# Linear attention into a routed and a dense MLP: other first loads, finer waits for weights, and a first expert tile that is found from one expert's ranks

**Profile.** The page is one execution under the profiler, slowest core; times in us unless marked ns, Lnnn a source line. Parts: engine busy times, 40 slices in busy tenths (PEclk is TensorE's granted clock), DMA queues, the critical chain, the costliest instruction groups (busy, mean ns, idle before and its releaser), DMA issues.

```text
span 825.2 us, 16731 instructions
## 1 busy us (share of the span) xinstructions
PE 796.1 (96%) x6392; PEld 717.8 (87%) x6392; DVE 357.3 (43%) x693; ACT 261.3 (32%) x525; POOL 302.1 (37%) x284
## 2 busy tenths in 40 slices
PE   6999999998999999999999999999999999999996
PEld 5898888987888887888888888999989999899994
DVE  4655679896544443444544544221212212122120
ACT  6697677752222234212222400111211112111111
POOL 4372344423777459815655682001010000100001
PEclk9999999999999999999999999999999999999998
DMA  5747255313582366333332620201010010100000
GB/s 142 228 124 223 85 155 155 104 54 116 200 267 108 128 221 225 128 128 115 128 128 115 230 66 14 65 27 44 22 52 14 27 51 13 51 0 13 27 1 38
DMA packets 54550, 83.12 MB, mean 101 GB/s; under 512 B 9104, under 2 KB 30864, under 8 KB 53712
## 3 DMA queue, kind: packets, MB, share of 16 engines
q1 hardware_dynamic: 39856, 39.25, 15.3%
q10 hardware_dynamic: 10464, 31.46, 10.5%
q0 software_dynamic: 4160, 11.43, 4.1%
HBM read 66.11 MB, written 16.01 MB: 100 GB/s over the span
## 4 chain that ended last, share of the span: by engine, by line
PE 83%; ACT 4%; DVE 4%; DMA 3%; POOL 3%; issue 2%; SPq 1%; POOLq 0%; ACTq 0%; DVEq 0%
PE up L774 9%; PE up L776 9%; PE up L775 9%; PE hp L719 5%; PE hp L720 5%; PE hp L721 5%; PE yp L743 5%; PE yp L741 5%; PE yp L742 5%; PE kv L577 3%; PE nd L629 3%; POOL w L431 2%; PE ht L729 2%; PE op L792 2%; PE op L790 2%; PE op L791 2%
## 5 line engine op out<-in xcount | busy, mean ns | idle before, releaser
L431 POOL TENSOR_TENSOR w<-raw,w 128x512 fp32r<-128x512 f32 x144 | 181.1, 1290 | 85.9 <-ACT w L906 85.7
L906 ACT CAST w<-raw 128x512 fp32r<-128x512 f32 x144 | 80.6, 619 | 192.9 <-DMA raw<-w 164.2
L518 POOL DMA_INDIRECT out<-os_,tag_s x18 | 17.5, 972 | 299.3 <-ACT os_ L1011 299.3
L774 PE MATMUL up<-yh,w 128*128 128x384 f32 x288 | 96.8, 336 | 0.9 <-DVE yl L1322 0.9
L776 PE MATMUL up<-yh,w 128*128 128x384 f32 x288 | 96.4, 335 | 0.0
L775 PE MATMUL up<-yl,w 128*128 128x384 f32 x288 | 96.3, 334 | 0.0
L1352 DVE TENSOR_TENSOR m<-up,m 128x384 f32<-128x384 f32 x36 | 20.1, 558 | 174.9 <-PE up L776 174.9
L996 ACT COPY m<-up 128x384 f32<-128x384 f32 x36 | 17.4, 482 | 210.3 <-PE up L776 210.3
L719 PE MATMUL hp<-w,xh 128*128 x200 | 80.7, 403 | 2.7 <-POOL w L431 1.9
L741 PE MATMUL yp<-w,hh 128*128 x200 | 80.4, 402 | 0.0
L720 PE MATMUL hp<-w,xl 128*128 x200 | 78.7, 393 | 0.0
(11 more groups left out here) (222 smaller groups left out, 1643.1 us busy)
## 6 DMA issues: line engine op xcount, KB each, us to landing
raw<-w ACTq DMA_DIRECT2D x24, 1024.0 KB, 6.9
raw<-w SPq DMA_DIRECT2D x8, 1024.0 KB, 7.1
ys<-yo SPq DMA_DIRECT2D x25, 256.0 KB, 4.0
raw<-wx ACTq DMA_DIRECT2D x6, 1024.0 KB, 6.2
kr<-kx SPq DMA_DIRECT2D x24, 192.0 KB, 3.7
vs<-v SPq DMA_DIRECT2D x24, 192.0 KB, 3.8
qr<-qx SPq DMA_DIRECT2D x18, 256.0 KB, 3.3
xd<-xo SPq DMA_DIRECT2D x18, 256.0 KB, 2.8
```

The lines of the kernel that those rows point to most:

```text
L431: nc.gpsimd.tensor_tensor(half(m, LO)[:, cols], fetched(m)[:, cols], half(m, HI)[:, cols], ALU.subtract).then_inc(w_low, 1)
L774: nc.tensor.matmul(into, up_weight(HI, fm, k, j), yh[odd][:, k, :], start=k == 0, stop=False)
L906: nc.scalar.copy(half(n, HI)[:, cols], fetched(n)[:, cols]).then_inc(w_hi, 1)
```

**Old kernel.**

- median of three runs: 824.9 us (823.48 to 825.64)
- profiled execution, its own time: 826.91 us
- its span: 825.2 us
- TensorE matmuls (PE) busy: 796.1 us, 96%
- VectorE (DVE) busy: 357.3 us, 43%
- GpSimd (POOL) busy: 302.1 us, 37%
- ScalarE (ACT) busy: 261.3 us, 32%
- mean granted clock of TensorE: 0.995 of full speed

**Task.**

```python
def phi(x):
    proj = np.einsum('bhsd,df->bhsf', x, w_phi)              # 4 x 8 heads, 576 tokens, 64 -> 128
    proj = proj - np.max(np.abs(proj), axis=-1, keepdims=True)
    return np.concatenate([np.exp(proj), np.exp(-proj)], axis=-1)
q_p, k_p = (phi(q), phi(k))
kv = np.einsum('bhsf,bhsd->bhfd', k_p, v)
z = np.sum(k_p, axis=2)
num = np.einsum('bhsf,bhfd->bhsd', q_p, kv)
den = np.einsum('bhsf,bhf->bhs', q_p, z)[..., None] + 1e-06
x = (num / den)                                              # rearranged to 2304 tokens x 512
...
expert_idx = np.argmax(xn @ en.T / tau, axis=1)              # 8 experts, xn and en of unit length
gate_w = probs[np.arange(N), expert_idx]
for e in range(E):
    mask = expert_idx == e
    if not mask.any():
        continue
    h = np.maximum(x[mask] @ w1[e], 0.0)                     # 512 -> 1024
    out[mask] = gate_w[mask, None] * (h @ w2[e])             # 1024 -> 512
...
h = np.maximum(np.maximum(x @ w1, x @ w2), x @ w3)           # 512 -> 768, three times
return (h @ w_out).astype(np.float32)
```

**Patch.**

- The projection weights are loaded on ScalarE's queue, once; ScalarE casts their high part. VectorE computes the low part of the first keys. The embedding is loaded ahead of the second keys.
- The first expert tile always belongs to expert 0. Its tokens are found from that expert's ranks alone, with two one-column matmuls for each token tile, and it is gathered by itself. Tiles 1 to 7 follow from the general inversion, which now stands after the transposition of tile 0.
- Each expert has at least one tile, and experts are taken in order 0 to 7, so the table of present experts goes.
- TensorE waits for weights by pairs of chunks in the up product and by halves in the down product; chunks of the first matrix are split in the order in which they are used.
- The first tile's x is transposed into two places and split in halves. The last token tile is normalised in two halves. There is less filler, and the row one-hots are spread over steps.

```diff
@@ sync: first loads @@
             load_k(0)
-            sp.dma_start(wbd[:, :], w_bd).then_inc(w_in, 16)
+            sp.dma_start(embd[:, :, :], emb_bd).then_inc(emb_in, 16)
             load_k(1)
-            sp.dma_start(embd[:, :, :], emb_bd).then_inc(emb_in, 16)
@@ scalar, vector: first operations @@
+            act.dma_start(wbd[:, :], w_bd).then_inc(w_in, 16)
+            act.wait_ge(w_in, 16)
+            nc.scalar.copy(wbh[:, :], wbd[:, :]).then_inc(wh_set, 1)
...
+            dve.wait_ge(k_in[0], 16)
+            dve.wait_ge(k_hi, 1)
+            nc.vector.tensor_tensor(kl[:, 0], kr[:, 0], kh[:, 0], ALU.subtract).then_inc(k_split, 1)
@@ order of the chunks @@
+        def piece(n, c):
+            if n < 2 * E and n % 2 == 0:
+                c = c % KD * 2 + c // KD
+            return slice(c * PC, (c + 1) * PC)
@@ gpsimd @@
+            pool.wait_ge(first_source, 1)
+            gather_tiles(0, 1)
             pool.wait_ge(source_set, 1)
-            gather_tiles(0, TA)
+            gather_tiles(1, TA)
@@ tensor: transition @@
+            def invert_first(first, end):
                 for t in range(first, end):
+                    rows = row_b[:, t, :] if t < RANKED[LAST][0] else zero_b[:, t - RANKED[LAST][0], :]
+                    for i in range(2):
+                        last = nc.tensor.matmul(pj[1][:, 0, 0:1], rows, til0_b[:, t, i:i + 1], start=t + i == 0,
+                                                stop=t + i == T)
...
-            keep_busy(9)
-            rank(len(RANKED) - 1)
+            pe.wait_ge(moved0, LAST)
+            pe.wait_ge(rows_set, RANKED[LAST][0])
+            invert_first(0, RANKED[LAST][0])
+            keep_busy(4)
+            rank_first()
+            keep_busy(4)
+            pe.wait_ge(moved0, LAST + 1)
+            invert_first(RANKED[LAST][0], T)
+            rank(LAST)
             pe.wait_ge(ke_copied, UNITS)
-            keep_busy(15)
-            invert(0)
...
-            keep_busy(20)
+            keep_busy(15)
             turn_tile(0)
-            keep_busy(6)
-            pe.wait_ge(order_set, 1)
+            invert(0)
@@ tensor: expert_up @@
-                pe.wait_ge(w_low, order * (2 * WC) + WC)
...
+                        if k % 2 == 0:
+                            pe.wait_ge(w_low, order * (2 * WC) + (n * KD + k + 2))
@@ tensor: expert_down @@
-                pe.wait_ge(w_low, order * (2 * WC) + 2 * WC)
...
+                    if k % (KF // 2) == 0:
+                        pe.wait_ge(w_low, order * (2 * WC) + (WC + k + KF // 2))
@@ vector: the first tile's indices @@
+            def source_first():
...
+                nc.vector.tensor_tensor(hot_b[:, tt, 0], lz[:, :, 0], gs[:, 2, tt], ALU.is_equal).then_inc(hot0_set, 1)
+                dve.wait_ge(hot0_set, 1)
+                move_first(tt, hot_b[:, tt, 0], n)
+                dve.wait_ge(ranked0, 1)
+                then(nc.vector.tensor_copy(zero_r[:, :], strided(rk[:, first * E:first * E + 1], (E, n))))
+                for i in range(n):
+                    one = nc.vector.tensor_scalar(zero_b[:, i, :], c_row[:, :], zero_r[:, i:i + 1], None, ALU.is_equal)
+                one.then_inc(moved0, 1)
...
+                dve.wait_ge(first_inverted, 1)
+                nc.vector.tensor_copy(source[:, 0:1], pj[1][:, 0, 0:1]).then_inc(first_source, 1)
```

More of the change, by code:

```diff
@@ L64, in program @@
     RANKED = [(0, 6), (6, 12), (12, 15), (15, 18)]
+    LAST = len(RANKED) - 1
     KP = KSTEPS // 2
@@ L149, in program @@
                 rowf = a("rowf", [P, T])
+                zero_r = a("zero_r", [P, 3])
+                zero_b = a("zero_b", [P, 3, P], BF16)
+                til0_b = a("til0_b", [P, T, 2], BF16)
                 sq = a("sq", [P, D])
@@ L208, in half, with turned_x @@
             return w_last[:, level, :] if n == LATE else w[:, n % SLOTS, level, :]
+        def turned_x(t, k, end=None):
+            part = slice(k, end) if end else k
+            return yp[:, :].rearrange("p (k n) -> p k n", n=P)[:, part, :] if t == 0 and k >= KD // 2 else xp[:, part, :]
+        def piece(n, c):
+            if n < 2 * E and n % 2 == 0:
+                c = c % KD * 2 + c // KD
+            return slice(c * PC, (c + 1) * PC)
         def fetched(n):
@@ L247, in program @@
             yt = a("yt", [P, KD, P])
-        w_in, wh_in, emb_in, tau_in, ident_set, consts_set, pads_set, ones_set = (
-            sem(n) for n in ("w_in", "wh_in", "emb_in", "tau_in", "ident_set", "consts_set", "pads_set", "ones_set"))
+        w_in, wh_set, emb_in, tau_in, ident_set, consts_set, pads_set, ones_set = (
+            sem(n) for n in ("w_in", "wh_set", "emb_in", "tau_in", "ident_set", "consts_set", "pads_set", "ones_set"))
         w_lo, emb_sq, emb_sums, emb_norm, scale_set = (
@@ L271, in program @@
                              "onehots_set"))
-        inverted, source_set = (sem(n) for n in ("inverted", "source_set"))
+        inverted, source_set, hot0_set, ranked0, moved0, rows_set, first_inverted, first_source = (
+            sem(n) for n in ("inverted", "source_set", "hot0_set", "ranked0", "moved0", "rows_set", "first_inverted", "first_source"))
         slot_free = sem("slot_free")
@@ L632, in numerate, with ranks_of @@
                 last.then_inc(numerated, 1)
+            def ranks_of(r, experts):
+                first, end = RANKED[r]
+                n = experts.stop - experts.start
+                for t in range(first, end):
+                    later = hot_b[:, t, experts].unsqueeze(1).to_broadcast([P, T - t, n])
+                    nc.tensor.matmul(rk[:, (t + 1) * E:(T + 1) * E].rearrange("p (t e) -> p t e", e=E)[:, :, experts],
+                                     one_b[:, :], later, start=t == 0, stop=False, skip_group_check=True)
+                return nc.tensor.matmul(rk[:, first * E:end * E].rearrange("p (t e) -> p t e", e=E)[:, :, experts],
+                                        tri_b[:, :], hot_b[:, first:end, experts], start=False, stop=end == T,
+                                        skip_group_check=True)
             def rank(r):
@@ L639, in rank, with rank_first @@
                     pe.wait_ge(rank_read, r)
-                first, end = RANKED[r]
-                for t in range(first, end):
[L642 to L647, removed]
+                ranks_of(r, slice(1 if r == LAST else 0, E)).then_inc(ranked, 1)
+            def rank_first():
+                pe.wait_ge(hot0_set, 1)
+                pe.wait_ge(rank_read, LAST)
+                ranks_of(LAST, slice(0, 1)).then_inc(ranked0, 1)
+            def invert_first(first, end):
+                for t in range(first, end):
+                    rows = row_b[:, t, :] if t < RANKED[LAST][0] else zero_b[:, t - RANKED[LAST][0], :]
+                    for i in range(2):
+                        last = nc.tensor.matmul(pj[1][:, 0, 0:1], rows, til0_b[:, t, i:i + 1], start=t + i == 0,
+                                                stop=t + i == T)
+                if end == T:
+                    last.then_inc(first_inverted, 1)
             def invert(part):
                 pe.wait_ge(onehots_set, part + 1)
-                cols = slice(0, TA) if part == 0 else slice(TA, TILES)
+                cols = slice(1, TA) if part == 0 else slice(TA, TILES)
                 n = cols.stop - cols.start
@@ L702, in turn_tile, with weights @@
                 for k in range(KD):
-                    last = nc.tensor.transpose(xp[:, k, :], xt[:, t, k * P:(k + 1) * P], ident[:, :])
+                    last = nc.tensor.transpose(turned_x(t, k), xt[:, t, k * P:(k + 1) * P], ident[:, :])
                 last.then_inc(xt_turned, 1)
-            def weights(order, k, cols):
+            def weights(t, order, k, cols):
                 slot = (order * 2 + k) % SLOTS
+                if t == 0:
+                    return (w[:, slot, level, cols] for level in (HI, LO))
                 return (w[:, ds(slot, 1), level, cols].rearrange("p s n -> p (s n)") for level in (HI, LO))
             def expert_up(t):
-                order = pe.value_load(table[0:1, t + ORDER:t + ORDER + 1], min_val=0, max_val=E - 1)
-                pe.wait_ge(x_lo, t + 1)
-                pe.wait_ge(w_low, order * (2 * WC) + WC)
+                order = pe.value_load(table[0:1, t + ORDER:t + ORDER + 1], min_val=0, max_val=E - 1) if t else 0
+                if t:
+                    pe.wait_ge(x_lo, t + 2)
                 for n in range(2):
@@ L717, in expert_up @@
                     for k in range(KD):
-                        hi, lo = weights(order, 0, slice(k * FF + n * 512, k * FF + n * 512 + 512))
+                        if t == 0 and n == 0 and k % 2 == 0:
+                            pe.wait_ge(x_lo, k // 2 + 1)
+                        if k % 2 == 0:
+                            pe.wait_ge(w_low, order * (2 * WC) + (n * KD + k + 2))
+                        hi, lo = weights(t, order, 0, slice(k * FF + n * 512, k * FF + n * 512 + 512))
```

(71 more changed lines are left out.)

66 lines of the change are left out of this document (16 added, 50 removed).

**Outcome.** Faster: a run takes 1.3% less time than it did.

The changed kernel takes 814.14 us (median of four runs, 813.3 to 816.02) against 825.27 us for the kernel before on the same chip: a ratio of 0.9872, with a 95% interval of 0.9847 to 0.9897. By the ratio that is 825.27 x 0.0128 = 10.6 us.

A forecast was written before the change was run, and what follows sets the result against it. TensorE is busy 96% of the span, so gains must come from its waits, filler or slow stretches. 824.9 - 0.9 - 4.0 - 3.6 = 816.4 us; predicted 816.5 us, range 813.5 to 821.0.

The forecast's parts named there:

- the transition to the experts: Between attention and experts: gather held by a store until about 187, first expert product near 193.9; 4.0 us saved.
- The stall for late weights: At 318 us, TensorE's 1.9 us wait for low weights and about 1.7 us of slow clock go: 3.6 us.
- the other VectorE work stays off the path: On VectorE, two more small groups per ranking and row one-hots spread over steps were claimed to stay off the path.
- The start: At kernel start, reordered embedding and projection-weight loads let TensorE begin projecting earlier than 6.89: 0.9 us off.
- The way to a slower kernel: Transition's thinner filler and small matmuls lower TensorE's clock, or second tile's gather comes late: 828 us; slower had chance 0.06.

**Why the prediction was right, and where it missed.**

The forecast was 816.5 us in a range of 813.5 to 821.0, from three terms (0.9, 4.0 and 3.6 us); 814.14 us were measured. The direction and the range held. That the number came within 2.4 us is in part luck: one term was too large by about 1.6 us, while 1.2 us of another and 2.1 us of a stage that the prediction left out were missing. The terms came out as follows.

**The main cause of the gain is the transition to the experts.** The first expert tile is gathered on indices that come from one expert's ranks alone. From the last reciprocal of attention to the first expert product the kernel before needed 15.4 us, the changed one 10.2. When the gather alone was made to wait for the general indices again, with all the early rank work still done, the same stretch took 16.1 us, and the kernel 820.86 us against 826.81 for the kernel before, a ratio of 0.9912 (0.9880 to 0.9944) where the whole change has 0.9872 (0.9847 to 0.9897). The intervals overlap, so the cause is shown by the stage of the traces and not by the medians. The prediction gave this step 4.0 us; it was 5.2. The mechanism was the forecast one: after the last reciprocal the indices took 3.25 us (181.37 - 178.12), and the store of the last token tile held the gather 0.1 us beyond them. Mis-sized was that store. The prediction let it hold the gather until 4.5 us after the reciprocal (187 against 182.5); it had landed after 3.35 (181.47 - 178.12), because the changed kernel writes the tile's halves ahead of the logits and starts the store 0.7 us after the reciprocal, where the kernel before started it after 2.5. From there all came 1.0 to 1.2 us early: the gathered tile had landed at 8.0 where 9.0 was forecast, and the first product started at 10.2 where 11.4 was. How much of the 5.2 us the early indices would give without the earlier store was not measured.

By the Trainium skill, page "DMA: Bandwidth & Descriptors", section "Anatomy of one DMA — SWDGE (gpsimd) path", a DMA of GpSimd costs about 2.0 us plus its bytes over 436 GB/s, an estimated 2.6 us for the 256 KB of such a gather. The trace has 3.64 us from issue to landing, 1.0 us more, and the measurement decides; without the 1.23 us of GpSimd's own instruction 2.4 us are left.

**The stall for late weights went, and the finer waits removed it.** The step was 1.9 us of waiting and 1.7 us of slow clock behind it, 3.6 together. With the waits for all eight chunks put back into the changed kernel, a wait of 1.7 us for GpSimd returned and the expert stage, from the first expert product to the first dense one, grew from 304.5 to 306.5 us. With the finer waits and their order of chunks alone in the kernel before, no such wait was left, the stage fell from 308.3 to 304.7 us, and the kernel had a ratio of 0.9962 (0.9938 to 0.9986), which is 3.1 us. The first half of the term is shown both ways. The second half, the clock, is no fixed part of the stall: in the kernel before the clock was 0.53 of full speed from 318.5 to 322, near the lower level of 1.2 GHz, after a wait of 1.9 us; in the run with the coarse waits put back, after 1.7 us, it stayed at 1.00. The prediction read one execution's clock as the price of the wait.

The Trainium skill, page "TensorE: Matmul & The Clock Gate", section "Part 1: The HAM clock gate (the "warmup" mystery)", says that the clock follows how busy TensorE has lately been, and that the number of slow matmuls at the start of a kernel varies from run to run. The traces of this case show such a variation in mid-kernel too: two kernels with the same transition and expert code showed 304.5 us and 306.1 us for the expert stage, the latter with a clock of 0.61 from 190 to 193.

**The step that failed is "the other VectorE work stays off the path".** The prediction took the spreading of the row one-hots over steps as neutral, and did not price the later casts of the query tiles on ScalarE at all. The token phase, from the first query projection to the last reciprocal of attention, went from 96.1 to 94.0 us. The larger cause is the casts. Each tile needs two pairs of exponentials from ScalarE; the kernel before puts the cast of a query tile and of a weight chunk, 1.25 us, between the pairs, and TensorE's second half of products comes later for it. With the later casts the four exponentials run in one piece, a tile takes 4.6 us and not 5.0, and by the eighth tile, which comes before any burst of one-hots, 2.8 us are won. With the casts at their old step the phase took 96.6 us and stood at the eighth tile where the kernel before stood. The bursts are the step that the sentence named: with the one-hots written in bursts again the phase took 96.3 us. A burst of six (1.26 us) stood ahead of the normalisation that TensorE's next products need, TensorE sat 2.08 us, and 1.2 us were lost by the next tile. Of the 2.3 us in all, up to 1.7 can be a slow clock that followed in that execution, so the size of the bursts' part is known only as 0.6 to 2.3 us, and why the two parts do not add up in the last ten tiles stays open. The trace of before held the hint, waits of the numerator products of 2.9 us for ScalarE and 1.6 us without a releaser, and the prediction passed over it.

**The start was read rightly but is not shown to pay.** The first projection came 0.97 us earlier (5.92 against 6.89), as forecast (0.9). With the first loads put back the kernel took 816.14 us, a ratio of 0.9881 against 0.9872, which is within both intervals. The first query projection stood at 84.1, 85.0 and 87.8 us in three kernels whose code up to there is the same, so the key phase, the stage in which keys are projected, varies by more than the term.

**The sum.** What repeats is 2.1 us of the token phase, 5.2 of the transition and 2.0 of the expert stage, 9.3 us; the start's 0.97 makes it 10.3 if it pays. The ratio gives 10.6. The profiled pair differs by 13.6, because the execution of before also had the clock dip (308.3 - 306.5 = 1.8 us), and the one of after an early key phase. The three terms, 8.5 us, were under the truth: the transition was 1.2 us under, the 2.1 us of the token phase were missing, and the stall's term was 3.6 us with one execution's slow clock in it, where its wait alone is worth 2.0. How often the kernel before has that dip was not measured (the mean granted clock of its executions ran from 0.992 to 0.998); the finer waits alone gave 3.1 us by the medians, between the two.

**The way to a slower kernel did not come.** The second tile's gather, issued later than before, held nobody in the changed kernel. Its clock did not dip there either. Of the five kernels that undo one part of the change, four had a dip around the first expert tile in their profile, and their expert stage was about 306.0 us, 1.5 us more, a third of what the transition won. The two profiles with the old transition had none there. That the thinner filler is the reason is not shown: one of the four had 18 filler matmuls more.

**What to carry to other kernels.**

When a phase waits for a whole index computation, look for the one tile whose indices follow from a part of it, and start its load alone; the rest then runs behind that load. Wait for as many chunks as the next instructions read, and write the chunks in the order of reading. VectorE work that no one waits for still costs when it stands in a burst ahead of an operation that TensorE needs: read its place in the engine's order, not only its total. The same holds for a cast between two operations that feed TensorE: two casts of 0.6 us on ScalarE cost 0.4 us a tile, though TensorE's recorded waits hardly showed it.

**What was not expected of the hardware.**

TensorE's clock falls after short gaps in some executions and not in others. After a wait of 1.9 us it was 0.53 for 3.5 us, after one of 2.1 us 0.57 for 4 us, and after one of 1.7 us it stayed at 1.00. A dip at the first expert tile came with about 1.5 us more each time (expert stages of 305.9 to 306.1 against 304.5 and 304.7).

The stages whose pace the engines set repeated to 0.1 or 0.2 us from kernel to kernel (the token phase 94.0 us in all four kernels with its new code, the transition 10.2 in four of five, and 10.6 in the fifth), while the key phase varied by 3.7 us with the same code. Small parts of a change can be priced by stage where the medians, with intervals of 0.3%, can't.
